# Moving chunk preparation, square splits, mixes and weight splits within the queues of a fused attention and two-layer kernel

**Trace summary.** One profiled execution on the slowest core, in us unless ns is written; L12 is line 12 of the kernel. 1 busy time (PEld: TensorE's weight loads), 2 busy tenths in 40 slices (PEclk: granted clock), 3 DMA queues, 4 the chain that ended last, 5 costly groups with the idle time before them and its releaser, 6 DMA issues.

```text
span 643.1 us, 10850 instructions
## 1 busy us (share of the span) xinstructions
PE 578.4 (90%) x3690; PEld 561.7 (87%) x3690; DVE 454.2 (71%) x663; ACT 360.8 (56%) x788; POOL 88.8 (14%) x105
## 2 busy tenths in 40 slices
PE   0756998979998979998979999699999999999994
PEld 1756988979998979998979999599999999999993
DVE  7767966976757977757977755756767767767662
ACT  1458664737664737655727654635556666656551
POOL 3451601320301320301310300000000000000000
PEclk9877999989999989999989999889999999999997
DMA  8972330523330523330521005500201202002002
GB/s 141 278 109 39 62 61 27 88 50 87 60 65 24 94 41 86 61 61 29 93 37 49 0 12 197 170 21 19 74 1 73 75 1 74 0 1 75 1 0 76
DMA packets 44438, 40.41 MB, mean 63 GB/s; under 512 B 2800, under 2 KB 42096, under 8 KB 44400
## 3 DMA queue, kind: packets, MB, share of 16 engines
q1 hardware_dynamic: 40944, 35.22, 24.8%
q10 hardware_dynamic: 3456, 4.72, 2.1%
HBM read 30.49 MB, written 9.44 MB: 62 GB/s over the span
## 4 chain that ended last, share of the span: by engine, by line
PE 37%; DVE 28%; ACT 14%; issue 10%; DMA 2%; SPq 1%; DVEq 0%; ACTq 0%
PE ps_mm L89 9%; PE ps_mm L91 8%; PE ps_mm L90 8%; DVE cv L800 5%; DVE gate L808 5%; DVE cv L803 4%; ACT cv L563 4%; DVE sqs L767 4%; ACT gate L569 4%; ACT h L555 2%; PE ps_y L940 2%; PE ps_y L941 2%; PE ps_y L942 2%; PE ps_scores L913 2%; DVE sq L762 2%
## 5 line engine op out<-in xcount | busy, mean ns | idle before, releaser
L485 ACT ACTIVATE xT<-ps_y 32x128 f32<-32x128 f32 (+2 forms) x216 | 58.1, 269 | 61.7 <-PE ps_y L942 55.6
L89 PE MATMUL ps_mm<-sqs,wv 128*128 128x384 f32 x192 | 67.8, 353 | 18.0 <-DVE sqs L767 17.4
L89 PE MATMUL ps_mm<-xm_k,wk 128*128 128x384 f32 x192 | 67.2, 350 | 0.0
L767 DVE TENSOR_TENSOR sqs<-sq,sqs 128x384 fp32r<-128x384 f32 x64 | 52.5, 823 | 20.3 <-ACT sqs L511 19.9
L91 PE MATMUL ps_mm<-sqs,wv 128*128 128x384 f32 x192 | 65.7, 342 | 0.0
L90 PE MATMUL ps_mm<-sqs,wv 128*128 128x384 f32 x192 | 65.4, 341 | 0.0
L91 PE MATMUL ps_mm<-xm_k,wk 128*128 128x384 f32 x192 | 64.5, 336 | 0.0
L90 PE MATMUL ps_mm<-xm_k,wk 128*128 128x384 f32 x192 | 64.4, 336 | 0.0
L434 POOL TENSOR_TENSOR qd<-raw,qd 112x512 f32<-112x512 f32 x24 | 28.7, 1197 | 255.4 <-DVE qd L714 255.4
L569 ACT ACTIVATE gate<-cv 128x768 f32<-128x768 f32 x32 | 27.1, 847 | 61.6 <-DVE cv L803 56.3
L89 PEld LDWEIGHTS ps_mm<-sqs,wv 128*128 128x128 f32 x192 | 36.5, 190 | 22.9 <-DVE sqs L767 22.8
(11 more groups left out here) (135 smaller groups left out, 1656.2 us busy)
## 6 DMA issues: line engine op xcount, KB each, us to landing
raw<-in_qka SPq DMA_DIRECT2D x48, 288.0 KB, 5.5
vraw<-in_v SPq DMA_DIRECT2D x24, 192.0 KB, 2.4
x_scratch<-rs ACTq DMA_DIRECT2D x24, 192.0 KB, 1.9
x<-x_scratch SPq DMA_DIRECT2D x12, 384.0 KB, 4.4
out_y<-ys SPq DMA_DIRECT2D x24, 192.0 KB, 2.1
sq_landing<-in_w_k SPq DMA_DIRECT2D x3, 512.0 KB, 9.4
stage<-in_w_in SPq DMA_DIRECT2D x3, 512.0 KB, 5.1
stage<-in_w_out SPq DMA_DIRECT2D x8, 192.0 KB, 3.2
```

The source lines that it names most:

```text
L89: nc.tensor.matmul(out_ap, w_hi, x_hi, start=first, stop=False)
L485: last = nc.scalar.activation(xT[q0:q0 + rows, g, 1 + c * CH:1 + (c + 1) * CH], ps_y[r0:r0 + rows, p * CH:(p + 1) * CH], ACT.Copy)
L767: nc.vector.tensor_tensor(sqs[1][:, n % GF, :], sq[n % 2][:, :], sqs[0][:, n % GF, :].bitcast(f32), ALU.subtract).then_inc(sq_lo, 1)
```

**Starting point.**

| | us |
|---|---|
| median of 3 runs | 644.59 (642.99 to 646.43) |
| the profiled execution's own time | 644.79 |
| span of its trace | 643.1 |
| TensorE busy | 578.4 (90%) |
| VectorE busy | 454.2 (71%) |
| ScalarE busy | 360.8 (56%) |
| GpSimd busy | 88.8 (14%) |

**Reference program.**

```python
for t in range(S):                                   # attention, per batch and head
    state = alpha[:, :, t, :, None] * state + k[:, :, t] (outer) v[:, :, t]
    y[:, :, t] = q[:, :, t] @ state

xk = mu_k * x + (1 - mu_k) * x_prev                  # first layer; x_prev: tokens shifted by one
xr = mu_r * x + (1 - mu_r) * x_prev
x = sigmoid(xr @ w_r) * (maximum(xk @ w_k, 0) ** 2 @ w_v)

h = maximum(x @ w_in, 0)                             # second layer
conv_out = conv_w[0] * h[t-1] + conv_w[1] * h[t] + conv_w[2] * h[t+1]
out = (h * sigmoid(conv_out)) @ w_out
```

**Modification.** The preparation of a chunk gets a step of its own, `D`, ahead of the `A1` that needs it by more than one step; `after` gets two buffers and `qd` three. The split of a half's last square gets a step `Q` right behind its hidden tile instead of at the next value tile. In `FRONT` the mixes stand ahead of the value tiles, and `V 2` moves into `BACK`. At the start, the splits of `w_r` and `w_k` stand behind the `A1` steps (so behind the copy of the transposed keys), the subtractions of `w_k` go to VectorE, loads are issued in another order, and some fills move to GpSimd. In `LAST` the splits of the second layer's weights and input are steps `W`, `Y`, `Z`, and the high part of `w_in` goes to ScalarE.

```diff
-FRONT = [("R", 0), ("A1", 3), ("R", 1), ("R", 2), ("A2", 3), ("K", 0), ("K", 1), ("A1", 4),
-         ("K", 2), ("K", 3), ("A2", 4), ("K", 4), ("K", 5), ("A1", 5), ("K", 6), ("K", 7), ("A2", 5), ("V", 0),
-         ("X", 6), ("X", 7), ("V", 1), ("X", 8), ("X", 9), ("V", 2), ("X", 10), ("X", 11), ("S", 2)]
-BACK = [("R", 3), ("R", 4), ("R", 5), ("K", 8), ("A1", 0), ("K", 9), ("K", 10), ("A2", 0), ("K", 11), ("A1", 1),
-        ("K", 12), ("K", 13), ("A2", 1), ("K", 14), ("A1", 2), ("K", 15), ("V", 3), ("A2", 2), ("X", 0), ("V", 4),
-        ("X", 1), ("X", 2), ("X", 3), ("V", 5), ("X", 4), ("X", 5), ("S", 5)]
+FRONT = [("R", 0), ("A1", 3), ("R", 1), ("R", 2), ("D", 4), ("A2", 3), ("K", 0), ("K", 1), ("A1", 4), ("K", 2),
+         ("D", 5), ("A2", 4), ("K", 3), ("K", 4), ("A1", 5), ("K", 5), ("A2", 5), ("K", 6), ("K", 7), ("Q", 7),
+         ("X", 6), ("X", 7), ("X", 8), ("V", 0), ("X", 9), ("X", 10), ("X", 11), ("V", 1)]
+BACK = [("D", 0), ("V", 2), ("S", 2), ("R", 3), ("R", 4), ("R", 5), ("K", 8), ("K", 9), ("A1", 0), ("K", 10), ("D", 1),
+        ("A2", 0), ("K", 11), ("A1", 1), ("K", 12), ("D", 2), ("A2", 1), ("K", 13), ("A1", 2), ("K", 14), ("D", 3),
+        ("A2", 2), ("K", 15), ("Q", 15), ("X", 0), ("X", 1), ("X", 2), ("V", 3), ("X", 3), ("X", 4), ("X", 5),
+        ("V", 4), ("V", 5), ("S", 5)]
-START = [(kind, c) for c in range(NC // 2) for kind in ("A1", "A2")] + [("X", m) for m in range(6)]
+START = [("D", 0), ("D", 1), ("A1", 0), ("D", 2), ("A2", 0), ("A1", 1), ("D", 3), ("A2", 1), ("A1", 2), ("A2", 2)]
+START += [("X", m) for m in range(6)]
-WEIGHT_STEPS = {("A2", 0): (0, 1, 2), ("A2", 1): (3, 4, 5), ("R", 0): (6, 7), ("R", 1): (8, 9), ("R", 2): (10, 11),
+WEIGHT_STEPS = {("A1", 1): (0, 1, 2), ("A1", 2): (3, 4, 5), ("R", 0): (6, 7), ("R", 1): (8, 9), ("R", 2): (10, 11),
                 ("K", 0): (12, 13)}
-SECOND_STEPS = {9: 0, 10: 1, 12: 2, 13: 3}
-LAST = [step for step in BACK if step[0] in "RKVS" and step not in (("V", 4), ("V", 5), ("S", 5))]
-LAST += [("H", 0), ("V", 4), ("H", 1), ("V", 5), ("S", 5)]
+LAST = [step for step in BACK if step[0] in "RKVSQ" and step not in (("V", 4), ("V", 5), ("S", 5))]
+LAST[LAST.index(("K", 11)):LAST.index(("K", 11))] = [("W", 0)]
+LAST[LAST.index(("K", 12)):LAST.index(("K", 12))] = [("W", 1)]
+LAST[LAST.index(("K", 13)):LAST.index(("K", 13))] = [("W", 2)]
+LAST[LAST.index(("V", 3)):LAST.index(("V", 3))] = [("Y", 0)]
+LAST += [("V", 4), ("Z", 0), ("H", 0), ("V", 5), ("S", 5), ("H", 1)]
...
-                after = sb("after", [ROWS, NP, GAP])
+                after = [sb(f"after{i}", [ROWS, NP, GAP]) for i in range(2)]
-                qd = [sb(f"qd{i}", [ROWS, NP, GAP]) for i in range(2)]
+                qd = [sb(f"qd{i}", [ROWS, NP, GAP]) for i in range(3)]
...
-                    for a in range(2):
+                    for a in (1, 0):
+                        if isinstance(b, int) and c < 3 and a == 0:
+                            sp.wait_ge(gaps, c + 1)
+                            sp.wait_ge(raw0_zeros, 1)
                         sp.dma_start(raw[i][64 * a:64 * a + D, :, :, 0:CH], qka[b, c, a]).then_inc(raw_in[i], 16)
...
-                        if c < 3:
-                            sp.wait_ge(gaps, c + 1)
                         load(0, c)
-                        if c == 1:
+                        if c == 2:
                             sp.dma_start(mus[:, :, :], mu).then_inc(mu_in, 16)
                             weights(wr)
-                        if c == 2:
                             weights(wk)
+                        if c == 3:
                             weights(wv)
...
+                def wi_high(g):                                          # ScalarE
+                    if g == 0:
+                        act.wait_ge(wi_in, 16 * GD)
+                        act.wait_ge(tile_done, NT * B + PLACE["R", 5] + 1)
+                    nc.scalar.activation(wi[0][:, g, :], stage2[:, g * FF:(g + 1) * FF], ACT.Copy).then_inc(w2_hi, 1)
...
-                        if kind == "V" and n % GD == 0:
-                            square_high(moe, GF * (n // GD) + GF - 1)
+                        if kind == "Q":
+                            square_high(moe, n)
...
-                        if b is None and (kind, n) == ("K", 15):
+                        if kind == "Z":
                             for g in range(GF):
                                 wo_high(g)
...
-                    hold(dve, state_done, b, NC - 1, c - 1 if c >= 1 else 0)   # VectorE, keys
+                    hold(dve, state_done, b, NC - 1, max(c - 2, 0))
+                    hold(dve, knat_ps, b, NC - 1, c - 1 if c >= 2 else 0)
...
-                    hold(dve, y_done, b, NC, c - 1)
+                    hold(dve, y_done, b, NC, c - 2)
                     hold(dve, seeds_done, b, NC, c + 2)
-                    nc.vector.tensor_tensor_scan(row(qd[i]), before, row(seeds), 1.0,
+                    nc.vector.tensor_tensor_scan(row(qd[c % 3]), before, row(seeds), 1.0,
                                                  ALU.mult, ALU.add).then_inc(decay_done, 1)
...
+                def w_low(n):                                            # VectorE, for w_k alone
+                    parts, g, width, src = LAND[n]
+                    dve.wait_ge(w_hi_done, n + 1)
+                    nc.vector.tensor_tensor(parts[1][:, g, :], src, parts[0][:, g, :].bitcast(f32),
+                                            ALU.subtract).then_inc(w_lo_done[GROUP[id(parts)]], 1)
...
                         if att:
+                            if kind == "D":
+                                keys(b, n)
                             if kind == "A1":
-                                if not first or n >= NC // 2:
-                                    probs_keep(b, n)
-                                if n + 1 < NC:
-                                    keys(b, n + 1)
-                                if first and n < NC // 2:
-                                    probs_keep(b, n)
+                                probs_keep(b, n)
```

More of the change, by code:

```diff
@@ L42 @@
 DVE_LOWS = tuple(range(NX))
[L45 removed]
+WEIGHT_STEPS = {("A1", 1): (0, 1, 2), ("A1", 2): (3, 4, 5), ("R", 0): (6, 7), ("R", 1): (8, 9), ("R", 2): (10, 11),
                 ("K", 0): (12, 13)}
[L47 to L49 removed]
+WEIGHTS_FOR = {("R", 0): (0, GD), ("K", 0): (1, GD), ("V", 0): (2, GF), ("X", 6): (2, GF), ("Q", 0): (2, 2)}
 NH = B * GF
 NGS = 3
[L52 to L53 removed]
+LAST = [step for step in BACK if step[0] in "RKVSQ" and step not in (("V", 4), ("V", 5), ("S", 5))]
[4 more added lines that the diff above has]
+LAST += [("V", 4), ("Z", 0), ("H", 0), ("V", 5), ("S", 5), ("H", 1)]
 HEAD = 2
@@ L97, in batch @@
     def batch(b, kind, n):
-        half = n // GF if kind == "K" else n // GD
-        return B if b is None else b if half else later(b)
+        half = n // GF if kind in "KQ" else n // GD
+        return B if b is None else b if half or (kind, n) in (("V", 2), ("S", 2)) else later(b)
     def row(t):
@@ L251, in network @@
             w_hi_done = sem("w_hi_done")
-            w_lo_done = sem("w_lo_done")
+            w_lo_done = [sem(f"w_lo_done{i}") for i in range(3)]
             gaps = attention("gaps")
+            raw0_zeros = attention("raw0_zeros")
             excess_done = attention("excess_done")
@@ L266, in network @@
             probs_done = attention("probs_done")
+            probs_zeros = attention("probs_zeros")
             update_done = attention("update_done")
@@ L405, in _ @@
             def _(pool):
+                if attends:
+                    nc.gpsimd.memset(raw[0][32:64, 0:3:2, :, 0:CH], 0.0).then_inc(raw0_zeros, 1)
+                    pool.wait_ge(raw0_zeros, 1)
                 nc.gpsimd.memset(xT[:, :, 0:1], 0.0).then_inc(consts, 1)
@@ L415, in _ @@
                     for s in state:
-                        nc.gpsimd.memset(s[:, :, :], 0.0)
+                        last = nc.gpsimd.memset(s[:, :, :], 0.0)
+                    last.then_inc(consts, 1)
                     for t in vpad:
-                        last = nc.gpsimd.memset(t[:, :, :, :], 0.0)
-                    last.then_inc(consts, 1)
+                        nc.gpsimd.memset(t[:, :, :, :], 0.0)
+                    for t in probs:
+                        last = nc.gpsimd.memset(t[:, :, :], 0.0)
+                    last.then_inc(probs_zeros, 1)
                 for s in stored:
@@ L426, in w_low @@
                     nc.gpsimd.tensor_tensor(parts[1][:, g, :], src, parts[0][:, g, :].bitcast(f32),
-                                            ALU.subtract).then_inc(w_lo_done, 1)
+                                            ALU.subtract).then_inc(w_lo_done[GROUP[id(parts)]], 1)
                 def queries(b, c):
-                    i = c % 2
+                    i, qds = c % 2, qd[c % 3]
                     hold(pool, decay_done, b, NC, c + 1)
+                    nc.gpsimd.tensor_tensor(qds[:, :, 1:GAP], raw[c % 3][:, 0, :, 0:CH], qds[:, :, 1:GAP],
```

(103 more changed lines are left out.)

3 lines of the change are left out of this document (removed).

**Effect.** Run time went down by 3.2%.

The changed kernel took 623.45 us (median of 4 runs, 622.24 to 624.56) against 643.9 us for the kernel before in the same comparison: a ratio of 0.9676, 95% interval 0.9641 to 0.9711. The span of its trace is 621.3 us against 643.1.

The account below looks back on a forecast made before the run. TensorE was taken to bound the long middle only in part, idling for VectorE and ScalarE work queued too late. Gains of 12 + 4 + 5 + 3 = 24 us from 644.6 gave about 621 us, range 608 to 634.

Parts of the forecast that it names:

- the change of layers: Between layers: loading earlier and splitting w_out behind the fourth value tile gives 3 us, beyond waits counted in the 17.4 us.
- The start: At the kernel's start: putting the ScalarE copy before weight splits recovers 5 of 7.3 us of state-update waits.
- the clock: Around the change of layers: the granted clock of 0.74 over 20 us should recover in part, 3 us.
- The three weight subtractions: At the start: moved from GpSimd to VectorE, some 1.2 us each, costing little.
- The last square: Value tiles wait 17.4 us in six places for its low part; earlier splitting and decay scans give back about 12 us.
- the score blocks: First score block of each later batch waits 1.9 us for late preparation, 5.8 us in all; 4 us counted as gain.
- The way to slower: In every batch, an advanced preparation awaits its load in VectorE's queue, delaying probabilities and squares: about 652 us.

**Why the prediction was right, and where its sum was not.**

The prediction said 621 us from a sum of 24 us; measured were 623.45 us, 20.5 us less than before. The main cause is the change of layers (last gate tile to first w_out product), 10.8 of the 21.8 us by which the traces differ: there the second layer's splits no longer stand in front of the split of the last square, for which TensorE waited. The start gave 8.0 us and the three passes (a batch of attention and first layer each) 2.9. Shared out by where the waits stood, the forecast was some 8 us for the change of layers, 5 for the start and 11 for the passes. So the mechanism held at two places of three, and that the total came this close is partly luck: 8 us too much in the passes stood against 6 us too little elsewhere.

**The main cause of the gain: the change of layers, 10.8 us.** The prediction had seen the chain through the loads of w_in and w_out and the w_out splits to the fourth value tile, and gave 3 us for the clock on top of the waits there. In the kernel before, TensorE's waits there and two stretches with its granted clock (third figure from the end) were:

```profile
PE ps_mm L89 <- DVE sqs L767: 6.8, 3, 3.7
```

```profile
414.00:419.00 5.00, 2.36 (x6) 1.54 (x6) 1.40 (x3) 3.82 (x9) 0.00 (x0) 0.50 0.63 222
419.00:424.00 5.00, 4.80 (x16) 4.80 (x17) 3.58 (x9) 0.49 (x1) 0.00 (x0) 0.54 0.01 2
```

The waits were 6.8 us, and the clock explains most of the other 4: behind the first wait it was at its lower level for nearly ten us, with matmuls of 384 columns starting 0.32 us apart instead of 0.175, which for the 18 of them comes to some 3 us (an estimate from these spacings). With the change it is 1.00 throughout. The Trainium skill, page "TensorE: Matmul & The Clock Gate", section "What's actually happening", names two levels, 1.2 and 2.4 GHz; the two spacings here, a factor of 1.8 apart, come near that factor of two.

With only the last pass put back as before, the kernel took 633.01 us (ratio 0.9794 to the kernel before, against 0.9676), and its trace shows 44.7 us in this stretch instead of 35.0: the w_out load (3.94 us) and high parts (2.98 us) again ended in front of the last square's split. With the mixes put back instead, the w_in load was issued some 6 us later against the gate tiles, and the stretch stayed at 35.0 us. So the places of the second layer's splits did it, not the earlier start of their loads.

**The start: 8.0 us instead of 5.** The step was right: the third chunk's key copy (`knat`) stood behind the high parts of w_k on ScalarE, and now stands ahead of them. First the kernel before, then the changed one, each with the state update that needs the copy:

```profile
37.43 2.95 ACT L536 ACTIVATE wk<-sq_landing 128x1024 fp32r<-128x1024 f32 x3
40.41 0.54 ACT L477 ACTIVATE knat<-ps_knat 128x448 f32<-128x448 f32 x1
```

```profile
41.05 1.78 PE L930 MATMUL ps_update<-vraw,knat 128*112 128x96 f32 x8 [4.62 <-issue]
```

```profile
32.67 0.54 ACT L488 ACTIVATE knat<-ps_knat 128x448 f32<-128x448 f32 x1
33.12 2.94 ACT L547 ACTIVATE wk<-sq_landing 128x1024 fp32r<-128x1024 f32 x3
```

```profile
33.32 1.00 PE L948 MATMUL ps_update<-vraw,knat 128*112 128x96 f32 x8 [1.66 <-ACT knat L488]
```

With the weight splits put back, the waits for the state update were 8.2 us again instead of 4.0, and the first gate tile came about 4 us later. The prediction counted the waits alone. From the first score block to the first gate tile the time fell from 39.2 to 33.3 us, but TensorE's waits in it only from 15.4 to 13.2 (others took some over, as the prediction said). The rest goes with the clock: the eight update matmuls above took 1.78 us before, where the granted clock was 0.53 over 40 to 45 us, and 1.00 us with the change, where it was 1.00 over 30 to 40 us. The prediction also left out the loads and fills: the first score block came 2.1 us earlier, and the first chunk's load is issued at 0.81 us, ahead of the fills, and not at 3.16 us; this is read from the two traces, no run took it apart. The three weight subtractions that moved to VectorE took 1.22 us each, as estimated, while TensorE was doing the third chunk's outputs; they cost nothing visible.

**The last square: the wait went, the gain did not come.** The prediction counted 12 of 17.4 us, and gave two reasons: the square is split right behind its tile, and the decay scans no longer stand before it. The wait did fall to 0.8 us, and the first reason is enough: with the preparations put back behind the score blocks it stayed away. But in the passes, where 10.6 us of it stood, the time fell by 2.9 us only, because new waits came up. TensorE waited 5.4 to 5.5 us in a pass before and still 4.3 to 4.7 us with the change.

**The step that failed: the score blocks.** The prediction said that the first score block of each later batch waits because its preparation comes late, counted 4 us for moving preparations ahead, and put the cost of their new places at nothing, apart from a load that lands late. These waits grew from 5.8 to 7.9 us. The first chunk's preparation did come earlier and that block no longer waits. But the second chunk's came later in VectorE's queue, although its name and its place in the list speak of being further ahead. VectorE in the back half of the second pass, kernel before (start us, us):

```profile
207.45 1.36 DVE L721 COPY_PREDICATED probs<-causal,ps_scores 128x1024 f32<-128x1024 int32 x1 [0.81 <-issue]
...
208.69 1.23 DVE L705 TENSOR_TENSOR_SCAN after<-raw,starts 112x516 f32<-112x516 f32 x1
```

and the changed kernel, with GpSimd's part of the preparation and the score block that waits for it:

```profile
197.58 0.56 DVE L781 TENSOR_TENSOR sq<-relu 128x384 f32<-128x384 f32 x1 [5.99 <-ACT relu L638]
...
200.09 1.38 DVE L738 COPY_PREDICATED probs<-causal,ps_scores 128x1024 f32<-128x1024 int32 x1
...
202.25 0.56 DVE L781 TENSOR_TENSOR sq<-relu 128x384 f32<-128x384 f32 x1 [0.78 <-ACT relu L638]
202.72 0.55 DVE L786 TENSOR_TENSOR sqs<-sq,sqs 128x384 fp32r<-128x384 f32 x1
203.19 1.23 DVE L721 TENSOR_TENSOR_SCAN after<-raw,starts 112x516 f32<-112x516 f32 x1
...
207.00 1.95 DVE L759 TENSOR_TENSOR state<-grown,after 48x192 f32<-48x192 f32 x2
```

```profile
206.43 1.09 POOL L446 TENSOR_TENSOR qd<-raw,qd 112x512 f32<-112x512 f32 x1 [12.97 <-DVE qd L731]
```

```profile
207.62 1.16 PE L931 MATMUL ps_scores<-qd,kd 48*128 48x128 f32 x16 [1.93 <-issue]
```

Before, the scan followed 1.24 us behind the start of the probabilities' copy. With the change a hidden tile's square and its split stand between, which wait for that tile on TensorE first, and the scan starts 3.10 us behind. So the queries are ready at 207.5 us and TensorE has stood 1.93 us. Just ahead of this stretch VectorE had been idle for 5.99 us. From one score block to the next TensorE also has two hidden tiles to do instead of three, about 1.6 us less cover. That is not what decides: with the preparations put back it has the same two tiles, and the wait is 0.3 us.

A second new wait, 1.5 to 1.6 us in each pass, stands before the outputs of the sixth chunk. The list now has one hidden tile instead of two between that chunk's score block and its outputs; in the second pass the probabilities' copy ended at 171.71 us and the outputs began at 171.81. This is read from the trace and no run took it apart; with the preparations put back it is 0.8 us.

Two runs show that the placing of the preparations is what kept the gain of the passes away. With the second chunk's preparation moved into that idle time, behind the third value tile, the kernel took 617.46 us (ratio 0.9577) and its passes 91.6 us. With the preparations put back to where the kernel before had them, right behind the score blocks, and all else of the change kept, it took 615.78 us (ratio 0.9535) and its passes 91.2 us, and the wait for the last square did not come back. So the new places of the preparations cost about 1.5%.

**The clock in the passes.** Before, the granted clock fell to 0.66 for 5 us behind each wait for the last square. In the changed kernel it fell in the first pass (0.83 over 105 to 115 us, 0.67 over the next five) and in the third (0.77 and 0.89 over 300 to 310 us), and not in the second, with nearly the same waits. What is missing to 1.00, times the stretch, gives an estimate of the loss: 1.7 us a pass before, and with the change at most 3.4 us in the first pass, none in the second and 1.7 in the third. This fits passes of 96.0, 93.5 and 94.8 us. What decided it in each pass stays open. In the two faster runs no pass shows a fall, so of the 9.4 and 10.8 us that their three passes are shorter, some 4 us are the clock and the rest the waits.

**The way to slower** that the prediction named, a preparation that waits for its load in every batch, did not occur: the scans waited 6.1 us for loads in all, at the start alone. The 652 us given for it was not worked out from rows.

**What to carry to other kernels.**

When a step is moved "ahead" in a list that all engines share, read its place in the queue of the engine that does it: what stands in front of it there, and what that in turn waits for, decides when it runs. A wait that disappears from the bottleneck engine is worth its time only if the next thing that engine needs is ready by then, so after such a change compare the time of the stretch and not the one wait. Splits of operands that are needed later, and that wait for a load, belong behind the last split that the running tile needs. Where TensorE's granted clock falls behind a wait, as it did here, count what the lower clock costs beside the wait itself.

**What the runs showed of the hardware.**

GpSimd's part of the preparation slows some VectorE operations that run beside it. Two multiplications into `state` took 0.72 us together where GpSimd was idle (in the kernel before) and 1.95 us (the row of 207.00 us above) where GpSimd worked from 206.43 to 208.7 us; with the preparations back behind the score blocks they took 0.92 us and the square's subtraction 1.50 us instead of 0.55. The two copies into `grown` just ahead of the slowed pair, which read PSUM, took 0.70 us together although GpSimd worked from 206.43 us on, against 0.71 us where it was idle. The cost moves from one operation to another and hardly goes away: over the span, the subtractions and the state products took 77.8 us before, 73.0 with the change and 72.2 with the preparations put back.

The Trainium skill, page "SBUF — State Buffer", section "Who interferes with whom", says that a VectorE instruction with two SBUF inputs contends with a GpSimd instruction that reads SBUF, because its second input comes through a shared read interface, and that the sharing is an exclusive lock. The trace agrees: with the preparations put back, a square's subtraction that began at 203.66 us, beside a GpSimd instruction of 203.37 to 204.69 us, ended at 205.16 us, 0.47 us behind that instruction, when alone it takes 0.55 us. In the changed kernel the slowed pair ended at 208.95 us, 0.2 us behind GpSimd's last instruction.

The granted clock fell in the first and the third pass of the changed kernel and not in the second, though the longest wait was 1.9 us in each; the passes differ by up to 2.5 us. One and the same loop can thus take different times within one run.
